# Whole float32 probabilities times v for every head, with query tiles alternating between two halves of the PSUM partitions

### What is the reference?

```python
scores = scale * np.matmul(q, k.transpose(0, 1, 3, 2))
mask = (rel >= 0) & (rel < window)
scores = np.where(mask, scores + bias[None], -1000000000.0)
attn = np.exp(scores - np.max(scores, axis=-1, keepdims=True))
attn = attn / (np.sum(attn, axis=-1, keepdims=True) + 1e-09)
x = np.matmul(attn, v)            # then (B*S, H*D) = (2304, 512)
for e in range(4):
    h = np.maximum(x @ w1[e], 0.0)
    out += p[:, e:e + 1] * (h @ w2[e])
```

### What does the change do?

Every head now multiplies whole float32 probabilities (`pt`) and v: ScalarE copies one bank of the transposed probabilities and VectorE the other, and GpSimd's split of v is gone. In `attend` the query tiles with an odd number write to PSUM partitions 64 to 127 of the output bank and those with an even number to partitions 0 to 63, and the blocks are issued in turn, one of an even tile and one of an odd one. The outputs of tiles 0 to 3 are then read in two strided multiplications, one for each half, instead of one.

```diff
 def load_v(n):
-    if n - VBUFS < WHOLE:
-        need(sp, o_ready[1], n - VBUFS + 1)
-    else:
-        sp.wait_ge(v_lo_done, n - VBUFS + 1 - WHOLE)
+    need(sp, o_ready[1], n - VBUFS + 1)
...
-def v_split(n):
-    raw = v_raw[n % VBUFS]
-    v_here(pool, n)
-    need(pool, o_ready[1], n)
-    pool.tensor_tensor(v_hi[:, :], raw[:, :], zero[:, 0:1].to_broadcast([P, VCOLS]), ALU.add)\
-        .then_inc(v_hi_done, 1)
-    pool.wait_ge(v_hi_done, n + 1 - WHOLE)
-    pool.tensor_tensor(v_lo[:, :], raw[:, :], v_hi[:, :].bitcast(F32),
-                       ALU.subtract).then_inc(v_lo_done, 1)
...
-def transposed_hi(n):
-    for b in range(2):
-        act.wait_ge(pt_ready[b], n + 1)
-        need(act, o_ready[1], n)
-        act.activation(pt_hi[:, b * BANKC:(b + 1) * BANKC], pt_bank[b][:, :],
-                       ACT.Copy).then_inc(pt_hi_done[b], 1)
+def transposed(n):
+    act.wait_ge(pt_ready[0], n + 1)
+    need(act, o_ready[1], n)
+    act.activation(pt[:, 0:BANKC], pt_bank[0][:, :], ACT.Copy).then_inc(pt_done[0], 1)
...
 # outputs(n)
-for lot, (_, q0, q1) in enumerate(LOTS):
-    dve.wait_ge(o_ready[lot], n + 1)
-    dve.tensor_tensor(x_kt[rows, h // 2, b * SEQ + q0:b * SEQ + q1],
-                      o_bank[lot][0:DH, O_COL[lot]:O_COL[lot] + q1 - q0], inv_bc[rows, q0:q1],
-                      ALU.mult).then_inc(x_done[lot], 1)
+x_row = x_kt[rows, h // 2, b * SEQ:(b + 1) * SEQ]
+dve.wait_ge(o_ready[0], n + 1)
+for turn in range(2):
+    dst, src, by = [
+        a.rearrange("d (i t c) -> d i t c", t=2, c=P)[:, :, turn, :]
+        for a in (x_row[:, 0:BANKC], o_bank[0][turn * DH:(turn + 1) * DH, :], inv_bc[rows, 0:BANKC])]
+    last = dve.tensor_tensor(dst, src, by, ALU.mult)
+last.then_inc(x_done[0], 1)
+dve.wait_ge(o_ready[1], n + 1)
+dve.tensor_tensor(x_row[:, BANKC:SEQ], o_bank[1][0:DH, O_COL[1]:O_COL[1] + LASTQ],
+                  inv_bc[rows, BANKC:SEQ], ALU.mult).then_inc(x_done[1], 1)
...
-def transposed_lo(n):
-    for b in range(2):
-        dve.wait_ge(pt_hi_done[b], n + 1 - WHOLE)
-        cols = slice(b * BANKC, (b + 1) * BANKC)
-        dve.tensor_tensor(pt_lo[:, cols], pt_bank[b][:, :], pt_hi[:, cols].bitcast(F32),
-                          ALU.subtract).then_inc(pt_lo_done[b], 1)
+def transposed(n):
+    dve.wait_ge(pt_ready[1], n + 1)
+    need(dve, o_ready[1], n)
+    dve.tensor_copy(pt[:, BANKC:2 * BANKC], pt_bank[1][:, :]).then_inc(pt_done[1], 1)
...
 # attend(n, lot)
 units, q0, _ = LOTS[lot]
-for u in units:
-    at0 = O_COL[lot] + u * P - q0
-    mine = [(kt, at) for (w, kt, _, _, at) in BLOCKS if w == u]
-    whole = ((v_raw[n % VBUFS], pt_whole),)
-    prods = [(vh, ph, kt, at) for kt, at in mine
-             for vh, ph in (whole if n < WHOLE else
-                            ((v_hi, pt_hi), (v_lo, pt_hi), (v_hi, pt_lo)))]
-    for m, (vh, ph, kt, at) in enumerate(prods):
-        last = pe.matmul(o_bank[lot][0:DH, at0:at0 + ROWS[u]], vh[:, kt * DH:(kt + 1) * DH],
-                         ph[:, at:at + ROWS[u]], start=m == 0, stop=m == len(prods) - 1)
+by_column = [[], []]
+for u in units:
+    mine = [(kt, at) for (w, kt, _, _, at) in BLOCKS if w == u]
+    by_column[u % 2] += [(u, kt, at, kt == mine[0][0], kt == mine[-1][0]) for kt, at in mine]
+for u, kt, at, first, final in filter(None, chain(*zip_longest(*by_column))):
+    at0, row0 = O_COL[lot] + u * P - q0, u % 2 * DH
+    last = pe.matmul(o_bank[lot][row0:row0 + DH, at0:at0 + ROWS[u]],
+                     v_raw[n % VBUFS][:, kt * DH:(kt + 1) * DH], pt[:, at:at + ROWS[u]],
+                     start=first, stop=final)
 last.then_inc(o_ready[lot], 1)
```

More of the change, by code:

```diff
@@ L1 @@
 from contextlib import ExitStack
+from itertools import chain, zip_longest
 import numpy as np
@@ L109 @@
 S2_ALONE = ALONE - 2
-WHOLE = ALONE - 2
 VBUFS = 2
@@ L180, in attention_experts @@
         v_raw = [sb(f"v_raw{i}", VCOLS, stack=place) for i in range(VBUFS)]
-        zero = sb("zero", 1, stack=place)
         q_stack = [sb(f"q_stack{i}", SEQ, F32R, place) for i in range(2)]
@@ L184, in attention_experts @@
         k_lo = [sb(f"k_lo{i}", SEQ, F32R, place) for i in range(2)]
-        v_hi = sb("v_hi", VCOLS, F32R, place)
-        v_lo = sb("v_lo", VCOLS, F32R, place)
         bias = sb("bias", HEADS * SPAN, stack=place)
         probs = [sb(f"probs{i}", PCOL[-1], stack=place) for i in range(2)]
[L189 to L193, removed]
+        pt = sb("pt", PTCOLS, stack=place)
         inv_bc = sb("inv_bc", SEQ, stack=place)
@@ L236, in attention_experts @@
         pt_pad_set = sem("pt_pad_set")
-        q_hi_done, k_hi_done, v_hi_done = sem("q_hi_done"), sem("k_hi_done"), sem("v_hi_done")
-        q_lo_done, k_lo_done, v_lo_done = sem("q_lo_done"), sem("k_lo_done"), sem("v_lo_done")
+        q_hi_done, k_hi_done = sem("q_hi_done"), sem("k_hi_done")
+        q_lo_done, k_lo_done = sem("q_lo_done"), sem("k_lo_done")
         scores_ready = [sem(f"scores_ready{j}") for j in range(len(SLOTS))]
@@ L246, in attention_experts @@
         pt_ready = [sem(f"pt_ready{j}") for j in range(2)]
-        pt_hi_done = [sem(f"pt_hi_done{j}") for j in range(2)]
-        pt_lo_done = [sem(f"pt_lo_done{j}") for j in range(2)]
+        pt_done = [sem(f"pt_done{j}") for j in range(2)]
         o_ready = [sem(f"o_ready{j}") for j in range(2)]
@@ L286, in v_here @@
         def v_here(eng, n):
-            eng.wait_ge(v_zeroed, 1 + VBUFS)
+            eng.wait_ge(v_zeroed, VBUFS)
             eng.wait_ge(v_in[n % VBUFS], (n // VBUFS + 1) * 32)
@@ L465, in _ @@
                 load_qk(sp, n)
-            sp.wait_ge(v_zeroed, 1 + VBUFS)
+            sp.wait_ge(v_zeroed, VBUFS)
             load_v(0)
@@ L540, in _ @@
                 .then_inc(dist_made, 1)
-            pool.memset(zero[:, :], 0.0).then_inc(v_zeroed, 1)
             for i in range(VBUFS):
@@ L552, in q_low @@
                 need(pool, k_lo_done, n - RAW)
-                need(pool, v_lo_done, n - 3 - WHOLE)
                 for c in FIRST_CHUNKS.get(n - 3, ()):
@@ L597, in _ @@
             for j in range(STEPS):
-                if live(j - 2) and j - 2 >= WHOLE:
-                    v_split(j - 2)
                 if live(j + 2) and j + 2 >= RAW:
@@ L670, in block_hi @@
                 act.activation(hs_hi[:, cols], src, ACT.Relu).then_inc(hs_hi_done[name], 1)
-            def transposed_whole(n):
+            def transposed(n):
                 act.wait_ge(pt_ready[0], n + 1)
                 need(act, o_ready[1], n)
-                act.activation(pt_whole[:, 0:BANKC], pt_bank[0][:, :], ACT.Copy).then_inc(pt_lo_done[0], 1)
-            def transposed_hi(n):
-                for b in range(2):
-                    act.wait_ge(pt_ready[b], n + 1)
-                    need(act, o_ready[1], n)
-                    act.activation(pt_hi[:, b * BANKC:(b + 1) * BANKC], pt_bank[b][:, :],
-                                   ACT.Copy).then_inc(pt_hi_done[b], 1)
+                act.activation(pt[:, 0:BANKC], pt_bank[0][:, :], ACT.Copy).then_inc(pt_done[0], 1)
             def exponents(n):
@@ L703, in _ @@
                 if live(j - 2):
-                    (transposed_whole if j - 2 < WHOLE else transposed_hi)(j - 2)
+                    transposed(j - 2)
                 hook(j - 1, 1, piece)
@@ L929, in outputs @@
                     dve.wait_ge(scores_ready[2], n + 4)
-                for lot, (_, q0, q1) in enumerate(LOTS):
-                    dve.wait_ge(o_ready[lot], n + 1)
-                    dve.tensor_tensor(x_kt[rows, h // 2, b * SEQ + q0:b * SEQ + q1],
-                                      o_bank[lot][0:DH, O_COL[lot]:O_COL[lot] + q1 - q0], inv_bc[rows, q0:q1],
-                                      ALU.mult).then_inc(x_done[lot], 1)
-            def transposed_whole(n):
+                x_row = x_kt[rows, h // 2, b * SEQ:(b + 1) * SEQ]
[10 more added lines that the diff above has]
+            def transposed(n):
                 dve.wait_ge(pt_ready[1], n + 1)
                 need(dve, o_ready[1], n)
-                dve.tensor_copy(pt_whole[:, BANKC:2 * BANKC], pt_bank[1][:, :]).then_inc(pt_lo_done[1], 1)
-            def transposed_lo(n):
-                for b in range(2):
-                    dve.wait_ge(pt_hi_done[b], n + 1 - WHOLE)
-                    cols = slice(b * BANKC, (b + 1) * BANKC)
-                    dve.tensor_tensor(pt_lo[:, cols], pt_bank[b][:, :], pt_hi[:, cols].bitcast(F32),
-                                      ALU.subtract).then_inc(pt_lo_done[b], 1)
+                dve.tensor_copy(pt[:, BANKC:2 * BANKC], pt_bank[1][:, :]).then_inc(pt_done[1], 1)
             def hidden_lo(f, r, ps):
@@ L976, in _ @@
                 if live(j - 2):
-                    (transposed_whole if j - 2 < WHOLE else transposed_lo)(j - 2)
+                    transposed(j - 2)
                 if live(j - 3):
@@ L1070, in attend @@
             def attend(n, lot):
[L1071 to L1076, removed]
+                v_here(pe, n)
+                pe.wait_ge(pt_done[0], n + 1)
```

(16 more changed lines are left out.)

### Where does the old version spend its time?

The page is one execution under the profiler, slowest core; times in us unless marked ns, Lnnn a source line. Parts: engine busy times, 40 slices in busy tenths (PEclk is TensorE's granted clock), DMA queues, the critical chain, the costliest instruction groups (busy, mean ns, idle before and its releaser), DMA issues.

```text
span 932.2 us, 14772 instructions
## 1 busy us (share of the span) xinstructions
PE 905.5 (97%) x5239; PEld 815.4 (87%) x5239; DVE 536.2 (58%) x1276; ACT 380.4 (41%) x1021; POOL 216.4 (23%) x234
## 2 busy tenths in 40 slices
PE   6889999999999999999999999999999999999998
PEld 5778988989898998989989889899898898998996
DVE  5797877887544526753635836626357367264331
ACT  5586745654422423623405515324155254151320
POOL 4587855554213400000003320000024200000000
PEclk9999999999999999999999999999999999999999
DMA  6476444351132123232124233230332242303102
GB/s 189 152 224 214 146 157 139 113 185 47 50 111 71 35 91 117 76 113 91 46 80 136 89 124 116 90 114 6 120 124 91 96 153 91 114 1 113 57 25 77
DMA packets 58327, 97.47 MB, mean 105 GB/s; under 512 B 8816, under 2 KB 29456, under 8 KB 58256
## 3 DMA queue, kind: packets, MB, share of 16 engines
q1 hardware_dynamic: 54224, 80.03, 26.8%
q10 hardware_dynamic: 4032, 16.52, 5.5%
HBM read 72.85 MB, written 23.67 MB: 104 GB/s over the span
## 4 chain that ended last, share of the span: by engine, by line
PE 84%; DMA 6%; DVE 4%; issue 2%; POOL 2%; SPq 1%; ACT 1%; DVEq 0%; POOLq 0%
PE bank L1184 31%; PE bank L1166 19%; PE bank L1119 11%; PE bank L1128 10%; PE bank L1087 6%; PE bank L1101 4%; DMA stage<-w 4%; PE bank L1066 3%; POOL wc_lo L594 2%; DMA acc_dram<-acc 1%; DMA inv_bc<-inv_dram 1%; SPq L402 1%; ACT w_hi L627 0%; DVE acc L847 0%; DVE probs L894 0%
## 5 line engine op out<-in xcount | busy, mean ns | idle before, releaser
L1166 PE MATMUL bank<-xc_hi,wc_hi 128*128 128x384 f32 x504 | 169.9, 337 | 2.8 <-ACT snap L660 2.1
L1184 PE MATMUL bank<-w_hi,hs_hi 128*128 128x512 f32 x432 | 168.3, 389 | 1.1 <-DVE hs_lo L839 1.1
L1166 PE MATMUL bank<-xc_lo,wc_hi 128*128 128x384 f32 x504 | 168.6, 335 | 0.0
L1166 PE MATMUL bank<-xc_hi,wc_lo 128*128 128x384 f32 x504 | 168.6, 334 | 0.0
L1184 PE MATMUL bank<-w_hi,hs_lo 128*128 128x512 f32 x432 | 168.4, 390 | 0.0
L1184 PE MATMUL bank<-w_lo,hs_hi 128*128 128x512 f32 x432 | 168.3, 390 | 0.0
L660 ACT ACTIVATE snap<-bank 128x384 f32<-128x384 f32 x108 | 52.7, 488 | 228.1 <-PE bank L1166 227.9
L594 POOL TENSOR_TENSOR wc_lo<-stage,wc_hi 128x256 fp32r<-128x256 f32 x36 | 28.2, 811 | 409.0 <-DVE w_sums L796 409.0
L847 DVE SCALAR_TENSOR_TENSOR acc<-bank,share,acc 128x512 f32<-128x512 f32 x54 | 40.5, 749 | 138.7 <-PE bank L1184 138.7
L1166 PEld LDWEIGHTS bank<-xc_hi,wc_hi 128*128 128x128 f32 x504 | 94.6, 188 | 7.3 <-ACT snap L660 4.3
L839 DVE SCALAR_TENSOR_TENSOR hs_lo<-snap,hs_hi 128x384 fp32r<-128x384 f32 x108 | 63.8, 590 | 60.2 <-ACT hs_hi L670 58.5
(11 more groups left out here) (97 smaller groups left out, 1694.8 us busy)
## 6 DMA issues: line engine op xcount, KB each, us to landing
stage<-w SPq DMA_DIRECT2D x128, 128.0 KB, 2.5
qk_raw<-qk ACTq DMA_DIRECT2D x28, 576.0 KB, 4.4
acc_dram<-acc SPq DMA_DIRECT2D x54, 256.0 KB, 2.0
acc<-acc_dram SPq DMA_DIRECT2D x54, 256.0 KB, 2.8
xs<-x_dram SPq DMA_DIRECT2D x16, 768.0 KB, 5.0
inv_bc<-inv_dram SPq DMA_DIRECT2D x32, 144.0 KB, 3.1
x_dram<-x SPq DMA_DIRECT2D x4, 1152.0 KB, 6.1
out<-acc SPq DMA_DIRECT2D x18, 256.0 KB, 2.0
```

What stands on the lines that cost most here:

```text
L1166: last = pe.matmul(ps[:, 0:GROUP], wt[:, w], xt[:, at], start=first and k == 0 and m == 0, stop=k == HALF_K - 1 and m == 2, skip_group_che ...
L1184: last = pe.matmul(y_later[t % 2][:, :], ht[:, h], wt[:, f * DM:(f + 1) * DM], start=at == 0 and m == 0, stop=at == FT - 1 and m == 2)
```

### How fast was the old version?

| What | Value |
|---|---|
| Time, median of 3 | 935.72 us |
| Profiled execution: its time, its span | 934.03 us, 932.2 us |
| TensorE busy (share of the span) | 905.5 us (97%) |
| VectorE, ScalarE, GpSimd busy | 536.2, 380.4, 216.4 us |
| Share of the chain that ended last: `attend` (L1087), transposes (L1101), scores (L1066) | 6%, 4%, 3% |
| Share of that chain: expert matmuls (L1184, L1166, L1119, L1128) | 31%, 19%, 11%, 10% |

### What was predicted before the run?

The prediction took TensorE to bound the kernel where the change acts. Gains of about 12 us in 23 split heads, 3 in nine whole heads and 2 from shorter waits made about 17 us: 919 us, range 910 to 938.

### Did it help?

Run time went down by 1.7%.

The changed kernel takes 919.02 us (median of 4 runs, 916.11 to 923.48), beside 934.88 us for the kernel before (932.82 to 938.27). The ratio is 0.9829 with a 95% interval of 0.9803 to 0.9856, that is 13.5 to 18.4 us less. The profiled execution took 923.48 us; its span is 921.7 us, 10.5 less than the span before.

A forecast was written before the change was run, and what follows sets the result against it.

The forecast's parts named there:

- TensorE bounds the kernel where the product stands, so its time goes straight to the end: From 150 to 200 us TensorE is busy for all 50.00 us, so product time counts in full; expert work only moves up.
- A whole product in the old order costs 1.90 us instead of 1.63: In 23 split heads, whole products without overlap would cost 0.27 us a head more, about 6 us.
- The prediction's other way out: Products for different halves run one after the other: 6 us more against some 3 us shorter waits, 939 us; no separate chance.
- With overlap a product takes 1.1 us: In 23 split heads, products for both partition halves run together, saving 0.5 us a head, about 12 us.
- The nine heads that were whole already save 3 us: Nine already whole heads save up to 0.8 us each; TensorE is not always the limit there, so 3 us counted.
- Shorter waits, 2 us: TensorE's wait for split probabilities before the transposes, 2.9 us in the stretch, mostly goes; counted as 2 us.
- The dearer output multiplication: On VectorE, one output product of 679 ns becomes two strided ones, somewhat dearer together; no total given.

### Why was the prediction right?

The kernel became faster, 919.02 us beside 934.88, because two float32 products whose outputs lie in different halves of the PSUM partitions run on TensorE at the same time. With every other part of the change in place, but all tiles in one half and one output multiplication, the kernel took 938.56 us, slower than before (ratio 1.0047, 1.002 to 1.0074); the halves are worth 19.5 us. In one half a head's product takes 1.90 us, in two halves in turn 1.03.

- *TensorE bounds the kernel where the product stands, so its time goes straight to the end.* Right from the twelfth head on. There, from 150 to 200 us, TensorE is busy for 50.00 of 50 us before and after, a plain step of the pipeline (one head, no wait in it) fell from 8.16 to 7.56 us, and what was won by the last head, 10.42 us in the profiled execution, is the difference of the spans, 10.5.
- *A whole product in the old order costs 1.90 us instead of 1.63.* Right: with one half only it takes 1.90 us, and the plain step grew to 8.43 us, by 0.27. The prediction's other way out (939 us if products for different halves ran one after the other) rested on this; the kernel with one half only took 938.56 us.
- *With overlap a product takes 1.1 us.* It took 1.03, so a head that was split saved 0.60 us where 0.5 was reckoned: 23 heads make 13.8 us if each saves that, not 12. The prediction gave the last tile no partner and 0.25 us of its own. In the trace its four pieces, known by their 64 columns, start 0.71 to 0.88 us after the product's first piece, and the last two pieces of the odd tiles start at 0.71 and 0.82 us: the last tile, in the lower half, runs beside the last odd tile.
- *The nine heads that were whole already save 3 us.* This is the term that failed. With only these heads changed, the kernel took 934.81 us, ratio 1.0005 (0.9985 to 1.0024): a gain of 1.4 us at the most. From 40 to 70 us, where these heads run, VectorE is busy for 27.64 of 30 us in the kernel before, which left at most 2.4 us to win. With only these heads changed it is busy for 27.80, and the shorter product left TensorE idle: 21.39 us busy instead of 25.35. What held TensorE up there was not settled: VectorE, or the reciprocals' way through DRAM and back, on which the chain that ended last then runs for 43% of that stretch. The prediction read its bound at 150 to 200 us. For the first steps it allowed that TensorE is not always the limit and put 3 us in place of up to 7.2 (nine times 0.8), without a row from there.
- *Shorter waits, 2 us.* About right: the stretch from head 11 to head 31 got 14.57 us shorter, 2.57 more than the 12.0 of its twenty shorter products. Of that, 1.89 us is in two steps where the transposes had waited 1.47 and 1.48 us for the split probabilities. (In its 939 us the prediction took the same waits at 3 us.) The dearer output multiplication (two times 419 ns instead of 679) cost nothing that can be seen where TensorE sets the pace.

Put together with the measured sizes, 13.8 for the heads that were split, 0 for the first nine and 2.6 for the waits make 16.4 us; measured were 15.9, with an interval of 13.5 to 18.4. The predicted 17 was 12, 3 and 2: one term too large and one too small, and the hit to the microsecond owes something to that.

The page "TensorEngine Tiling (Array Packing)" of the Trainium skill, section "Key Properties", says that different tiles can load weights and multiply in parallel. This case's trace agrees for float32 in two halves of 64 columns: two pieces started within 20 ns, and 18 pieces took 1.03 us instead of 1.90.

### What carries over to other kernels?

Where matmuls with 64 output partitions stand on a stretch that TensorE bounds, alternate their outputs between the lower and the upper 64 PSUM partitions: here nine float32 products went from 1.90 to 1.03 us, and that turned a change that alone loses (three short matmuls back to one long one) into a gain. Read the bound for each stage by itself: the shorter product was worth 0.60 us a head beside the expert, where it replaced the split one, and nothing that could be measured in the first nine heads, where VectorE is busy for 27.64 of 30 us. And when an overlap is to be taken away in an experiment, put everything on one half; with the halves issued one after the other a product still took 1.29 us, and most of the gain stayed (921.88 us beside 919.02).

### What did the runs show of the hardware that was not expected?

Matmuls of one half overtook those of the other. With six pieces of the even half issued ahead of eight of the odd one, four pieces had started 0.29 us after the first, the fourth 6 ns behind the third, where one half alone had started three; the product took 1.29 us, nearer to the 1.03 in turn than to the 1.90 in one half. The page "TensorE: Matmul & The Clock Gate" of the Trainium skill, section "The mechanism", under "What overlaps and what doesn't", calls matmuls strictly first in, first out, without reordering; for pieces of different halves this trace does not agree, and the measurement decides.

TensorE's clock fell in the first heads. In the profiled execution of the changed kernel two neighbouring stretches there read (the stretch, its length, busy us of TensorE, of its weight loads, of VectorE, ScalarE and GpSimd, each with a count; then granted clock, DMA share, GB/s):

```profile
60.00:65.00 5.00, 2.42 (x21) 1.78 (x18) 4.89 (x17) 4.46 (x15) 4.37 (x5) 0.86 0.58 178
65.00:70.00 5.00, 5.00 (x34) 4.38 (x33) 3.91 (x16) 1.17 (x3) 1.79 (x3) 0.50 0.43 152
```

TensorE was busy for 2.42 of 5 us, and in the next 5 us the granted clock was 0.50, that is 1.2 GHz. A product that ran there, in two halves and in turn, took 68.61 - 66.70 = 1.91 us, no less than one in one half at the full clock:

```profile
66.70 1.97 PE L1048 MATMUL bank<-pt,v_raw 128*64 128x128 f32 x18
68.61 0.38 PE L1071 MATMUL bank<-ident,inv 128*5 128x128 f32 x1
```

With four more matmuls a step in TensorE's idle time the clock from 40 to 70 us was 1.00 instead of 0.78. Short products are not the whole of it, for the profiled execution with all tiles in one half, where they are long, read 0.89 in that stretch. Whether a low clock costs time is not plain either. In the twenty runs of the kernel before measured beside the runs with one half only and with only the first nine heads changed, a lower clock over the whole run goes with a longer time (938.75 us at 0.990, 928.68 at 0.998). But of the four runs of the changed kernel, at 0.983 to 0.994, the quickest, 916.11 us, had 0.985. And the twelve runs with only those heads changed, at 0.985 to 0.996, took no longer than those twenty, at 0.990 to 1.000. The kernel with the four more matmuls took 915.43 us, with an interval that overlaps that of the changed kernel, so what the clock costs here was not settled.
